# Attention and two expert layers in one kernel: order of logits, splits, router rounds and output sums at the second layer's beginning

### Which function is being tuned?

```python
# attention in chunks of 64 over q, k, v of (4, 8, 576, 64); its output is x, 2304 tokens x 512
scores = scale * (q_c @ k_c.T); attn = softmax(scores); x = attn @ v_c

# first layer: w_in 512 x 2048, w_out 2048 x 512
h = x @ w_in
x = (h - tanh(h)) @ w_out

# second layer: 8 experts, w1 8 x 512 x 1024, w2 8 x 1024 x 512
logits = x @ w_gate
P = exp(logits - logits.max())
for _ in range(8):
    P /= P.sum(1, keepdims=True) + 1e-09
    P /= P.sum(0, keepdims=True) + 1e-09
    P *= N / E
for e in range(E):
    out += P[:, e:e + 1] * (np.maximum(x @ w1[e], 0.0) @ w2[e])
```

### Which lines change?

Six reorderings and nothing else; no work is added or dropped.

- The logits of a token tile (8 matmuls) are issued one at a time between Strassen products, no longer as a block of 48.
- At the second layer's beginning ScalarE and VectorE do the evictions and the up-weight splits ahead of the Y2 operand sets; the sets come later, in another order (B22 ahead of T1), with other slots of the ring; the exponential and the first row sums stand later too, and half of the down chunks stand ahead of the last C21 split.
- In the second layer's first down products each router round stands ahead of the weight split it followed.
- In the first layer's down products the output sums 0 and 1 stand ahead of the two steps of the C21 gate, and p4 follows the third down product instead of the second.
- At the attention's end p1 stands ahead of the attend and turn beside it, and the second up weights are loaded two steps later.
- The first down of the second layer waits for the negated maximum before it writes its third bank.

```diff
@@ -114,7 +114,7 @@
...
         ring = nc.alloc_sbuf_tensor_at("ring", [128, 4, 2, WIDE], fp32r, offset=acc01_at)
-        RING1, RING2 = (0, 1, 0, 1, 0, 1, 0), (0, 1, 2, 3, 0, 1, 0)
+        RING1, RING2 = (0, 1, 0, 1, 0, 1, 0), (2, 3, 0, 1, 0, 1, 0)
@@ -349,7 +349,7 @@
...
         X1, X2, Y0, Y1, Y2 = range(5)
         PAIR_OF = (1, 2, 0, 1, 2)
-        SET_ORDER = (B11, B21, T1, B22, T2, T3, T4)
+        SET_ORDER = (B11, B21, B22, T1, T2, T3, T4)
         SET_ADD = {T1: 1, T2: 2, T3: 3, T4: 4}
@@ -392,8 +392,8 @@
...
-        UP_LOADS = (4, 13)
-        MIX_AT = {6: ((0, 0),), 7: ((0, 1),), 9: ((0, 2),), 10: ((0, 3),), 15: ((1, 0),), 16: ((1, 1),)}
+        UP_LOADS = (4, 15)
+        MIX_AT = {6: ((0, 0),), 7: ((0, 1),), 9: ((0, 2),), 10: ((0, 3),), 16: ((1, 0),), 17: ((1, 1),)}
         TAILS_AT = {1: (1, 0), 2: (1, 1), 5: (2, 0), 6: (2, 1), 8: (3, 0), 9: (3, 1)}
         HI_AT = {5: ((B11, 0),), 7: ((T1, 0),), 9: ((B11, 1),), 11: ((T1, 1),), 13: ((B21, 0),), 14: ((B22, 0),),
@@ -942,24 +942,25 @@
...
                 nc.scalar.activation(P[:, :], P[:, :], ACT.Exp, bias=nmax).then_inc(gate_exp, 1)
+            quad(0, 0, after=lambda: up_plain_hi(quad2(0, 2), 2))
             set_his(Y2, range(0, 2))
-            quad(0, 0)
-            up_plain_hi(quad2(0, 2), 2)
-            set_his(Y2, range(2, 4))
             quad(0, 1, after=lambda: up_mixed_hi(quad2(0, 2), 2))
             up_plain_hi(quad2(0, 3), 3)
+            set_his(Y2, range(2, 3))
             quad(0, 2, after=lambda: up_mixed_hi(quad2(0, 3), 3), chunks=False)
-            exp_logits()
-            set_his(Y2, range(4, 6))
+            set_his(Y2, range(3, 5))
             for slot in (2, 3):
                 act.wait_ge(staged[slot], stagings(slot, Y2, 7))
             quad(0, 3, chunks=False)
-            set_his(Y2, range(6, 7))
             hide12(quad2(0, 3), 3)
+            set_his(Y2, range(5, 7))
             hide22(quad2(0, 3), 3)
+            exp_logits()
+            dn_chunk_hi(0, 4)
+            dn_chunk_hi(0, 5)
             hide21(quad2(0, 3), 3)
-            for x in range(4, KF):
-                dn_chunk_hi(0, x)
+            dn_chunk_hi(0, 6)
+            dn_chunk_hi(0, 7)
             up_plain_hi(quad2(1, 0), 0)
             up_mixed_hi(quad2(1, 0), 0)
@@ -1190,10 +1191,10 @@
...
                 g, part = SET_AT.get(i, (None, None))
                 up_plain_lo(u0, 0)
+                y(i, 1, 0)
                 gate21(i, 1)
+                y(i, 1, 1)
                 rest21(i, 1)
-                y(i, 1, 0)
-                y(i, 1, 1)
                 up_mixed_lo(u0, 0)
                 y(i, 1, 2)
@@ -1300,26 +1301,26 @@
...
             def outputs(i, e, order, last=False, before=lambda m: None):
+                before(0)
                 if not last:
                     up_mixed_lo(quad2(i + 1, 0), 0)
-                before(0)
                 add_out(i, e, order, 0)
                 add_out(i, e, order, 1)
+                before(2)
                 if not last:
                     up_plain_lo(quad2(i + 1, 1), 1)
-                before(2)
                 add_out(i, e, order, 2)
+                before(3)
                 if not last:
                     up_mixed_lo(quad2(i + 1, 1), 1)
-                before(3)
                 add_out(i, e, order, 3)
+                before(4)
                 if not last:
                     up_plain_lo(quad2(i + 1, 2), 2)
-                before(4)
                 add_out(i, e, order, 4)
+                before(5)
                 if not last:
                     up_mixed_lo(quad2(i + 1, 2), 2)
-                before(5)
                 add_out(i, e, order, 5)
@@ -1454,30 +1455,34 @@
...
+            quad(0, 0, after=lambda: up_plain_lo(quad2(0, 2), 2))
             set_low(Y2, 0)
             set_low(Y2, 1)
-            quad(0, 0)
+            quad(0, 1, after=lambda: up_mixed_lo(quad2(0, 2), 2))
             copy_gate(2)
             max_over_rows()
+            up_plain_lo(quad2(0, 3), 3)
             set_t1(Y2)
-            up_plain_lo(quad2(0, 2), 2)
-            quad(0, 1, after=lambda: (max_over_row(), up_mixed_lo(quad2(0, 2), 2)))
             set_low(Y2, 2)
+            quad(0, 2, after=lambda: (max_over_row(), up_mixed_lo(quad2(0, 3), 3)), chunks=False)
             set_low(Y2, 3)
-            up_plain_lo(quad2(0, 3), 3)
-            negate_max()
-            quad(0, 2, after=lambda: up_mixed_lo(quad2(0, 3), 3), chunks=False)
             set_t2(Y2)
             set_t3(Y2)
+            set_low(Y2, 4)
+            quad(0, 3, chunks=False)
+            low12(quad2(0, 3), 3)
+            negate_max()
             set_t4(Y2)
-            set_low(Y2, 4)
             set_low(Y2, 5)
-            quad(0, 3, chunks=False)
             set_low(Y2, 6)
+            make22(quad2(0, 3), 3)
+            low22(quad2(0, 3), 3)
             over_rows(0)
-            last_of_products(0)
-            for x in range(4, KF):
-                dn_chunk_lo(0, x)
+            dn_chunk_lo(0, 4)
+            dn_chunk_lo(0, 5)
+            low21(quad2(0, 3), 3)
+            dn_chunk_lo(0, 6)
+            dn_chunk_lo(0, 7)
             up_plain_lo(quad2(1, 0), 0)
             outputs(0, 0, 0, before=router_in_down)
@@ -1588,17 +1593,22 @@
...
                 strassen(X, Z_BANK[n], n, T4, A22).then_inc(p4_done, 1)
-            def quad(X, u, n, after_p6=lambda: None):
+            def quad(X, u, n, beside=lambda p: None):
+
                 p1(X, u, n)
+                beside(1)
                 p2(X, u, n)
+                beside(2)
                 if n:
                     p7(X, u - 1, n - 1)
                 p5(X, u, n)
+                beside(5)
                 p6(X, u, n)
-                after_p6()
+                beside(6)
                 if n:
                     p4(X, u - 1, n - 1)
                 p3(X, u, n)
+                beside(3)
             def down_part1(i, g, n):
@@ -1626,34 +1636,38 @@
...
                                         skip_group_check=True)
-            def second_quad1(X, i):
-                quad(X, quad1(i, 1), 1)
+            def second_quad1(X, i, beside=lambda p: None):
+                quad(X, quad1(i, 1), 1, beside)
             def down1(X, i):
...
                 p7(X, u, 1)
                 down_part1(i, 1, 0)
+                down_part1(i, 2, 0)
                 p4(X, u, 1)
-                down_part1(i, 2, 0)
                 for g in range(3):
                     down_part1(i, g, 1)
...
                         down_part1(i, g, n)
-            def logits(pair):
-
-                pe.wait_ge(gate_loaded, 16)
-                pe.wait_ge(acc_done, downs1((pair + 1) * PARTS, 0))
-                wait(pe, gate_copied, pair)
+            def logits(pair, t):
+
+                if t == 0:
+                    pe.wait_ge(gate_loaded, 16)
+                    pe.wait_ge(acc_done, downs1((pair + 1) * PARTS, 0))
+                    wait(pe, gate_copied, pair)
                 last = None
-                for t in range(2 * SUB):
-                    for kt in range(KD):
-                        last = nc.tensor.matmul(gate_ps(pair)[:, t * E:(t + 1) * E],
-                                                acc_of(pair)[:, kt, t * 128:(t + 1) * 128], wg[:, kt, :],
-                                                start=kt == 0, stop=kt == KD - 1)
-                last.then_inc(gate_ready, 1)
+                for kt in range(KD):
+                    last = nc.tensor.matmul(gate_ps(pair)[:, t * E:(t + 1) * E],
+                                            acc_of(pair)[:, kt, t * 128:(t + 1) * 128], wg[:, kt, :],
+                                            start=kt == 0, stop=kt == KD - 1)
+                if t == 2 * SUB - 1:
+                    last.then_inc(gate_ready, 1)
+
+            def logits_beside(pair, tile_at):
+                return lambda p: logits(pair, tile_at[p]) if p in tile_at else None
             def out_bank_free(i, m):
@@ -1719,6 +1733,7 @@
...
                 down_part(0, 1, (0, 1))
                 p4(set_b, u, 3)
+                pe.wait_ge(gate_nmax, 1)
                 down_part(0, 2, (0, 1))
                 sum_partitions(0)
@@ -1745,12 +1760,12 @@
...
             turn(STEPS)
             score(STEPS - 1)
+
+
+            pe.wait_ge(x0_lo, x0_at(B11, 1) + 1)
+            p1(set_a, 0, 0)
             attend(STEPS - 4)
             turn(STEPS + 1)
-
-
-            pe.wait_ge(x0_lo, x0_at(B11, 1) + 1)
-            p1(set_a, 0, 0)
             attend(STEPS - 3)
             pe.wait_ge(shifted, STEPS)
@@ -1770,22 +1785,24 @@
...
                 if i % PARTS == 0:
                     pe.wait_ge(set_lo, 7 * (i // PARTS))
-                quad(X, quad1(i, 0), 0)
                 if i in (PARTS + 1, 2 * PARTS + 1):
-                    logits(i // PARTS - 1)
-                second_quad1(X, i)
+                    pair = i // PARTS - 1
+                    quad(X, quad1(i, 0), 0, logits_beside(pair, {1: 0, 2: 1, 5: 2, 6: 3, 3: 4}))
```

(15 more changed lines are left out.)

### What did one profiled run look like?

The page is one execution under the profiler, slowest core; times in us unless marked ns, Lnnn a source line. Parts: engine busy times, 40 slices in busy tenths (PEclk is TensorE's granted clock), DMA queues, the critical chain, the costliest instruction groups (busy, mean ns, idle before and its releaser), DMA issues.

```text
span 2029.3 us, 31797 instructions
## 1 busy us (share of the span) xinstructions
PE 1978.4 (97%) x11251; PEld 1815.6 (89%) x11251; DVE 1242.6 (61%) x1893; ACT 855.0 (42%) x1545; POOL 633.6 (31%) x829
## 2 busy tenths in 40 slices
PE   7899999999889999999999999999999999999999
PEld 6799999999878999889988889998898988899988
DVE  6887777787666655545565455555456554555553
ACT  5755445454323444333443334443344433344331
POOL 6511211212133333333233333333323333333330
PEclk9999999999899999999999999999999999999999
DMA  9522222233422222112532122222152221222211
GB/s 214 122 63 68 58 63 63 63 100 128 148 63 64 76 73 74 60 58 72 191 94 64 61 62 72 72 72 62 62 200 85 73 62 61 63 72 72 72 60 44
DMA packets 118203, 167.79 MB, mean 83 GB/s; under 512 B 33392, under 2 KB 66672, under 8 KB 118128
## 3 DMA queue, kind: packets, MB, share of 16 engines
q1 hardware_dynamic: 98288, 113.42, 19.1%
q0 software_dynamic: 18240, 52.97, 8.6%
q10 hardware_dynamic: 1600, 0.39, 0.1%
HBM read 151.01 MB, written 15.73 MB: 82 GB/s over the span
## 4 chain that ended last, share of the span: by engine, by line
PE 77%; DVE 8%; issue 4%; ACT 4%; DMA 3%; POOL 2%; SPq 1%; DVEq 0%; POOLq 0%; ACTq 0%
PE ps L1556 12%; PE ps L1558 12%; PE ps L1557 12%; PE ps L1674 12%; PE ps L1675 12%; PE ps L1673 12%; DMA up_raw<-in_moe_w 2%; PE ps L1624 2%; PE ps L1626 1%; PE ps L1625 1%; DVE up_lo L1076 1%; PE ps L1653 1%; DVE up_lo L1081 1%; DVE dn_lo L1086 1%; ACT up_hi L729 1%
## 5 line engine op out<-in xcount | busy, mean ns | idle before, releaser
L1556 PE MATMUL ps<-set_b,up_hi 128*128 128x384 f32 x1456 | 492.4, 338 | 13.3 <-DVE kept L1109 6.0
L1558 PE MATMUL ps<-set_b,up_lo 128*128 128x384 f32 x1456 | 489.9, 336 | 0.0
L1557 PE MATMUL ps<-set_b,up_hi 128*128 128x384 f32 x1456 | 489.8, 336 | 0.0
L588 POOL DMA_DIRECT2D up_raw<-in_moe_w x276 | 200.3, 730 | 450.7 <-DVE up_lo L1081 418.7
L1556 PEld LDWEIGHTS ps<-set_b,up_hi 128*128 128x128 f32 x1456 | 275.8, 189 | 20.8 <-DVE kept L1109 8.0
L1557 PEld LDWEIGHTS ps<-set_b,up_hi 128*128 128x128 f32 x1456 | 275.7, 189 | 3.0
L1558 PEld LDWEIGHTS ps<-set_b,up_lo 128*128 128x128 f32 x1456 | 275.4, 189 | 0.0
L1292 DVE SCALAR_TENSOR_TENSOR acc<-ps,P,acc 128x512 f32<-128x512 f32 x126 | 94.6, 750 | 274.8 <-PE ps L1675 274.8
L725 ACT ACTIVATE up_hi<-up_raw 128x768 fp32r<-128x768 f32 x120 | 101.2, 843 | 377.8 <-DMA up_raw<-in_moe_w 321.0
L607 POOL TENSOR_TENSOR up_raw<-up_raw 128x256 f32<-128x256 f32 x120 | 90.6, 755 | 446.8 <-DVE up_lo L1076 446.5
L1674 PE MATMUL ps<-dn_lo,h_hi 128*128 128x512 f32 x576 | 226.4, 393 | 0.0
(11 more groups left out here) (132 smaller groups left out, 3373.2 us busy)
## 6 DMA issues: line engine op xcount, KB each, us to landing
dn_raw<-in_moe_w SPq DMA_DIRECT2D x192, 256.0 KB, 2.7
up_raw<-in_moe_w POOLq DMA_DIRECT2D x92, 256.0 KB, 3.2
up_raw<-in_moe_w POOLq DMA_DIRECT2D x184, 128.0 KB, 2.9
dn_raw<-in_moe_w_out SPq DMA_DIRECT2D x48, 256.0 KB, 2.7
xs<-ring SPq DMA_DIRECT2D x28, 384.0 KB, 3.3
set_b<-xs SPq DMA_DIRECT2D x12, 768.0 KB, 5.8
up_raw<-in_moe_w_in SPq DMA_DIRECT2D x24, 256.0 KB, 2.8
up_raw<-in_moe_w_in SPq DMA_DIRECT2D x48, 128.0 KB, 2.8
```

The source lines that it names most:

```text
L588: pool.dma_start(up_raw[:, at * 256:at * 256 + width].rearrange("p (k f) -> p k f", f=128), w1_v[ds(e, 1), :, kt, f * 128:(f + 1) * 128].r ...
L1556: nc.tensor.matmul(dst, ah, bh, start=first and kt == 0, stop=False, skip_group_check=True)
L1557: nc.tensor.matmul(dst, ah, bl, start=False, stop=False, skip_group_check=True)
L1558: last = nc.tensor.matmul(dst, al, bh, start=False, stop=kt == 1, skip_group_check=True)
```

### How fast was the old version?

| | |
|---|---|
| Time, median of 3 runs | 2023.26 us (2021.71 to 2024.59) |
| Profiled execution, its own time | 2030.99 us |
| Span of its profile | 2029.3 us |
| TensorE busy | 1978.4 us, 97% |
| VectorE busy | 1242.6 us, 61% |
| ScalarE busy | 855.0 us, 42% |
| GpSimd busy | 633.6 us, 31% |
| Matmuls of the logits | 144, 22.4 us |

### Did it help?

The kernel now needs 0.5% less time.

The changed kernel takes 2016.1 us, median of 12 executions (2012.97 to 2020.91); the kernel before, run beside it, 2026.65 us (2021.71 to 2030.05). The ratio is 0.995, 95% interval 0.9939 to 0.9961: 10.5 us faster. The profiled execution of the changed kernel took 2015.34 us, its span is 2013.7 us.

The account below looks back on a forecast made before the run. TensorE was taken to bound the kernel (97% of the span), with gains only from its waits and slow-clock stretches before 660 us. The terms summed to -28 us, less 4 us given back: -24 us, so 1999 us, range 1987 to 2012.

Parts of the forecast that it names:

- The premise that nothing is to be gained behind 660 us: From 660 us on TensorE has no idle and the change alters nothing, so all gain must come before that.
- Output sums ahead of the C21 split: Input layer: about 12 waits of down products for output sums, near 6 us, should go; -5 us.
- Logits of the first two pairs between products: Around the first two logits blocks, 3.5 us of full-rate work lost at each to the clock; half counted, -3.5 us.
- Second layer's beginning: With weights and evictions first, 7 of 9 us of waits for kept and 5 us of clock go: -12 us.
- Router rounds ahead of the splits: First down: partition sums wait 5.6 us for VectorE and the clock loses 3.6 us; rounds first give -7 us.
- Give-back of 4 us by late stores: Later operand copies delay their stores and with them the second half of the down weights: 4 us given back.
- Attention's end: At the attention's end the change fills a wait: -0.5 us.
- The strongest way to the other side: Late stores and splits hold TensorE 15 us in first down, mixed logits' clock 15 us more: 2029 us; slower had 0.04.

### Why was the prediction wrong?

The prediction was 1999 us (1987 to 2012) with faster the likeliest; measured were 2016.1 us against 2026.65 us. The direction was right, the size was not: 24 us were forecast (28 us less 4 us given back) and 10.5 us came. The premise that nothing is to be gained behind 660 us held: TensorE does wait there, but for 2.7 us in all.

**The main cause.** The whole gain comes from the first layer; the second layer's beginning gives nothing, mainly because the logits of the third token pair run at half clock, together with the products between them, for longer than the old block did. With the second layer put back as before and only the first layer and the attention's end changed, the kernel took 2015.46 us (ratio to the kernel before 0.9947) against the changed kernel's 2016.1 us (0.995). And with the third pair's tiles at the same places, but in an order and a bank in which the first tile needs no late output sum, the kernel took 2008.16 us (ratio to the kernel before 0.9896, 0.988 to 0.9913, against 0.995, 0.9939 to 0.9961): the clock from 484 to 507 us was 1.00 instead of 0.55, and the first seven products of the second layer took 12.55 us instead of 22.27 us. In the changed kernel TensorE waits 1.4 us for the last output sum ahead of the first tile; behind that gap the clock falls to 1.2 GHz at 486.2 us and stays there for 20.5 us, through all but the first of the tiles. Around the block of logits it was low for 13.7 us in the kernel before, and for 17.1 us in the one with the second layer put back. What the router rounds save in the first down (6.5 us) comes back as 6.8 us in the second expert.

The steps of the sum, one by one:

- *Output sums ahead of the C21 split: -5 us.* Right. The nine turns of the first layer from the second on that have no logits are 5.5 us shorter, and the waits on the sums are gone from the trace. No run takes the order of the sums and the later p4 apart.
- *Logits of the first two pairs between products: -3.5 us, counted half because of doubt about the clock.* Too small: the two turns are 7.9 us shorter, some 6.7 us of it by the logits if the sums gave 0.6 us in each as in the other turns. The granted clock around the first pair's logits was 1.00 instead of 0.93, and each of the two turns had 6.8 us of half clock before and none in the changed kernel, so the whole loss came back and not half of it.
- *Second layer's beginning: -12 us, 7 us of waits and 5 us of clock.* This step failed, in both terms: the way to the first down is 1.5 us longer. For the clock it reckoned with tiles between products that raise it, as for the first two pairs. What it missed is the dependency of the first tile: issued two products after the first layer's last down products, it needs the last output sum, which VectorE adds at 483.7 us and behind only after a weight split that itself waits for ScalarE and, through it, for GpSimd. So TensorE stands still for 1.4 us ahead of the mixed stretch, and the half clock on the way to the first down lasts 27.3 us instead of 20.5 us. For the first two pairs the sums were done a whole turn earlier, and the same density of tiles did no harm. With the gap taken away the half clock is 6.8 us and the way 42.1 us against 51.6 us before: -9.5 us, near the -12 us, but from other terms. Some 6.8 us of it are clock (13.7 us less at half clock). The waits gave little: TensorE's idle time there fell from 8.2 us to 7.1 us in the changed kernel and to 5.8 us without the gap, its waits for `kept` from 7.0 us to 4.4 and 4.6 us, so some 2.5 us where 7 us were taken.
- *Router rounds ahead of the splits: -7 us in the first down.* The first down is 6.5 us shorter, but the time of the kernel is not. With the rounds put back behind the splits, in one execution that kept full clock through the logits, the first down took 44.5 us and the second expert's first 14 products 16.4 us; with the rounds ahead and the third pair's tiles one product later, full clock there too, it was 39.2 us and 22.9 us: 153.0 us to the third expert either way. The two stretches together take 60.6 to 62.5 us in all eight traces, the kernel before included (62.0 us). The sum took the end of one wait for the end of the path.
- *Give-back of 4 us by late stores.* That something is given back was right, and its size, 6.8 us in the second expert, is of the same order; but that is luck, for the reason is not borne out. With nothing waiting for the stores of the last two operand sets the stretch to the third expert took 152.9 instead of 153.0 us; ScalarE then waited 3.74 us for the raw down weights instead, so its splits came only 1.0 us earlier. Of the 6.8 us, 4.2 us are longer waits of TensorE (5.0 us against 0.8 us) and 1.7 us come of 3.4 us at half clock between these waits. What the trace shows in the stores' place is the round trip of a quad's up weights, which ends in VectorE's low split of the mixed pieces. Before:

```profile
580.49 1.21 DVE L1081 TENSOR_TENSOR up_lo<-up_raw,up_hi 128x1024 fp32r<-128x1024 f32 x1
...
592.39 1.21 DVE L1081 TENSOR_TENSOR up_lo<-up_raw,up_hi 128x1024 fp32r<-128x1024 f32 x1
```

and changed:

```profile
566.15 1.21 DVE L1082 TENSOR_TENSOR up_lo<-up_raw,up_hi 128x1024 fp32r<-128x1024 f32 x1
...
573.04 1.54 DVE L1077 TENSOR_TENSOR up_lo<-up_raw,up_hi 128x768 fp32r<-128x768 f32 x1 [2.75 <-ACT up_hi L725]
...
577.93 1.22 DVE L1082 TENSOR_TENSOR up_lo<-up_raw,up_hi 128x1024 fp32r<-128x1024 f32 x1
...
586.44 1.53 DVE L1077 TENSOR_TENSOR up_lo<-up_raw,up_hi 128x768 fp32r<-128x768 f32 x1 [3.67 <-ACT up_hi L725]
```

(start us, us; one raw buffer is loaded, split, mixed and split again, and then freed for the next quad.) The period is 11.9 us before and 11.8 us changed, and both ends stand 14.3 to 14.5 us earlier in the changed trace. TensorE, 21.0 us ahead as it enters the second expert, falls back to 14.2 us ahead, to where the weights are. TensorE's wait of 0.7 us for ScalarE's `kept` (an eviction) stands behind the third quad's high split, the one of 2.0 us behind a sum that VectorE does after the third quad's low split, and one of 1.3 us behind a sum that follows the fourth quad's low split at 586.44 us. That this round trip is the limit is read from the traces and from the two kernels, with the rounds put back and with the stores left out, in which something else was moved and the stretch stayed at 153 us; no run shortened the round trip itself, so it is argued, not shown.
- *Attention's end: -0.5 us.* Not measurable: the first layer's second turn begins at 117.2 to 122.5 us in seven traces with it and at 119.8 us in the one without.

The kernel without the gap is some 21 us faster than the one before (ratio 0.9896), near the 24 us that were forecast, but this does not bear the sum out: in it the first two pairs' logits and the third pair's clock gave more than was forecast, and the waits at the second layer's beginning and the router rounds gave less.

That the clock falls behind the gap in nearly all executions but not in every one is read from their mean clock, to which 20.5 us at half clock make a difference of 0.005; only one execution of each kernel has a trace. Of the changed kernel's 12 executions 11 had 0.991 or 0.992 and the fastest, 2012.97 us, 0.995. With the rounds put back, nine of ten had 0.990 to 0.992 and took 2014.72 us and more; the tenth, with a gap of 1.30 us in its trace and full clock through the logits, had 0.995 and took 2005.58 us. Without the gap all five had 0.996 or 0.997. The gap thus makes the fall likely and not certain. The Trainium skill says in "TensorE: Matmul & The Clock Gate", section "What's actually happening", that the clock is gated by recent activity of the engine and that the monitor's window runs freely and does not start with the kernel. By that rule the same gap can fall either way, depending on when it comes; the two traces with gaps of 1.39 and 1.30 us, one at half and one at full clock, agree.

The strongest way to the other side, as the prediction put it (late stores and splits, and mixed logits that hold the clock down for 15 us), named the true risk: the half clock lasted 20.5 us. It was given a price but hardly any weight.

### What carries over to other kernels?

Small matmuls put between products paid here only while the clock was full: a token tile then cost 0.95 us, and at half clock 1.71 us with every product between at half speed, 5.7 us longer on that way than one block (in traces; the intervals of the two times overlap). So let the first of them wait for nothing: give it the input that is ready first, and look at when the last writer of its operand, and the last reader of its bank, is done, not only at where the instruction stands. And a wait that is taken off TensorE in one stage need not shorten the kernel: the 6.5 us taken out of the first down came back in the next expert, where, as far as the traces show, a weight buffer with a round trip of about 12 us per quad sets the pace.

### What was not expected of the hardware?

A gap of 1.4 us, with the small tiles between the products behind it, was followed by a half clock of 20.5 us that ended only when the tiles had ended; without the gap the same tiles and products kept full clock through all 11 us of them, and once they did so behind a gap of 1.30 us. The same mixed load thus ran to its end at full clock or, once the clock had fallen, at half. A second: eight matmuls that write 8 columns each took 0.95 us (119 ns each) at full clock, against 1.71 us (214 ns each) at half.
